# Attention: product with V four tile steps behind its exponential, five buffers for the parts, a head's last tile first in its step

**Profiler page.** How to read it: one execution, slowest core, us unless ns; L and a number is a source line. 1 busy time by engine, 2 the same in 40 slices (tenths; PEclk the granted TensorE clock), 3 DMA queues, 4 the chain that set the end, 5 groups by cost and what they waited for, 6 DMA issues and landing times.

```text
span 1276.3 us, 20214 instructions
## 1 busy us (share of the span) xinstructions
PE 1233.1 (97%) x7666; PEld 1128.8 (88%) x7666; DVE 624.1 (49%) x1254; ACT 531.0 (42%) x953; POOL 570.7 (45%) x411
## 2 busy tenths in 40 slices
PE   7999999999989999999999999999999999999998
PEld 6899999999868889999989998988999999899997
DVE  7888888888778112121212112125454536445443
ACT  6777787777752333233323334323221112112211
POOL 7999999999650635253343434444510101000000
PEclk8999999999989899999999999999999999999999
DMA  6545454544340433342434334353321102000000
GB/s 190 136 129 141 121 149 114 142 121 130 112 113 15 150 115 132 100 149 76 156 95 135 122 101 140 100 158 116 105 65 38 34 1 75 16 0 25 17 1 25
DMA packets 71408, 123.11 MB, mean 96 GB/s; under 512 B 11936, under 2 KB 30880, under 8 KB 71328
## 3 DMA queue, kind: packets, MB, share of 16 engines
q1 hardware_dynamic: 57856, 87.69, 24.0%
q0 software_dynamic: 6080, 19.93, 4.9%
q10 hardware_dynamic: 7392, 14.42, 3.0%
HBM read 82.43 MB, written 19.92 MB: 80 GB/s over the span
## 4 chain that ended last, share of the span: by engine, by line
PE 83%; POOL 6%; ACT 5%; DVE 3%; issue 2%; DMA 1%; ACTq 0%; DVEq 0%
PE h_ps L772 32%; PE y_ps L789 11%; PE y_ps L790 10%; PE y_ps L791 10%; PE o_acc L628 6%; POOL probs_lo L1476 3%; PE ring L579 2%; PE ring L592 2%; PE ring L580 2%; PE ring L593 2%; PE t_ps L750 2%; ACT probs_hi L888 1%; ACT qk_parts L896 1%; POOL region_a L1486 1%; ACT probs L880 1%
## 5 line engine op out<-in xcount | busy, mean ns | idle before, releaser
L772 PE MATMUL h_ps<-x_hi,region_a 128*128 128x384 f32 (+1 forms) x1408 | 338.8, 313 | 3.7 <-DVE x_lo L1368 3.7
L772 PEld LDWEIGHTS h_ps<-x_hi,region_a 128*128 128x128 f32 x1408 | 244.0, 189 | 9.4 <-DVE x_lo L1368 4.3
L1476 POOL TENSOR_TENSOR probs_lo<-probs,probs_hi 128x576 fp32r<-128x576 f32 x160 | 226.7, 1426 | 41.4 <-ACT probs_hi L888 41.2
L772 PE MATMUL h_ps<-x_lo,region_a 128*128 128x384 f32 (+1 forms) x704 | 218.7, 311 | 0.0
L1378 DVE SCALAR_TENSOR_TENSOR h_lo<-h_ps,h_hi 128x256 fp32r<-128x256 f32 (+1 forms) x128 | 62.6, 490 | 302.1 <-ACT h_hi L993 302.1
L996 ACT ACTIVATE h_hi<-act_out 128x384 fp32r<-128x384 f32 (+1 forms) x112 | 53.7, 480 | 305.9 <-DVE act_out L1389 305.9
L789 PE MATMUL y_ps<-region_b,h_hi 128*128 128x512 f32 x436 | 172.5, 396 | 1.5 <-DVE h_lo L1395 1.5
L791 PE MATMUL y_ps<-region_b,h_lo 128*128 128x512 f32 x436 | 170.8, 392 | 0.0
L790 PE MATMUL y_ps<-region_b,h_hi 128*128 128x512 f32 x436 | 170.8, 392 | 0.0
L1462 POOL TENSOR_TENSOR region_b<-stage,region_b 128x1024 fp32r<-128x1024 f32 x40 | 95.8, 2398 | 141.2 <-ACT region_b L869 141.1
L993 ACT ACTIVATE h_hi<-h_ps 128x256 fp32r<-128x256 f32 (+1 forms) x128 | 55.8, 437 | 237.7 <-PE h_ps L772 233.4
(11 more groups left out here) (241 smaller groups left out, 2408.2 us busy)
## 6 DMA issues: line engine op xcount, KB each, us to landing
stage<-in_moe_w SPq DMA_DIRECT2D x56, 512.0 KB, 3.7
qk_parts<-qk_parts SPq DMA_DIRECT2D x120, 160.0 KB, 2.5
qk_raw<-in_qk SPq DMA_DIRECT2D x32, 320.0 KB, 3.4
expert_rows<-rows_out ACTq DMA_DIRECT2D x8, 768.0 KB, 3.8
v_nat<-in_v SPq DMA_DIRECT2D x16, 320.0 KB, 3.3
early<-in_moe_w SPq DMA_DIRECT2D x16, 256.0 KB, 4.3
x_rows<-stage SPq DMA_DIRECT2D x16, 256.0 KB, 3.0
expert_rows<-rows_out ACTq DMA_DIRECT2D x8, 512.0 KB, 2.8
```

The source lines that it names most:

```text
L772: mm = pe.matmul(h_ps[:, c % 2, 0:width], wt, x[kind][:, cc, :], start=(n == 0), stop=(n == 3 * C - 1))
L1476: pool.tensor_tensor(probs_lo[:, m % 4, :], probs[:, m % 4, :], probs_hi[:, m % 4, :].bitcast(F32), ALU.subtract).then_inc(lo_done, 1)
```

**Starting point.**

| what | value |
|---|---|
| median of 3 runs | 1278.32 us (1275.55 to 1278.98) |
| the profiled execution: span | 1276.3 us |
| TensorE matmul busy | 1233.1 us (97%) |
| TensorE weight load busy | 1128.8 us (88%) |
| VectorE busy | 624.1 us (49%) |
| GpSimd busy | 570.7 us (45%) |
| ScalarE busy | 531.0 us (42%) |

**Task.**

```python
# q, k, v: (4, 8, 576, 64) f32, so 32 heads; tau = 0.02
scores = scale * np.matmul(q, k.transpose(0, 1, 3, 2))
thresh = np.max(scores, axis=-1, keepdims=True) - tau
scores = np.where(scores >= thresh, scores, -1000000000.0)
scores = scores - np.max(scores, axis=-1, keepdims=True)
attn = np.exp(scores)
attn = attn / (np.sum(attn, axis=-1, keepdims=True) + 1e-09)
return np.matmul(attn, v).astype(np.float32)
...
x = _moe_ref(x=x, **moe_kwargs)       # 2304 tokens, 8 experts, top 2
return _moe2_ref(x=x, **moe2_kwargs)  # 512 -> 2048 -> 512
```

**Change tried.** The product with V of a tile moves from step c+3 to step c+4 (`LAG`), and `probs_hi` and `probs_lo` get a fifth buffer; `probs` keeps four. The product of a head's last tile comes first in its step, ahead of both scores; the others stay behind them. ScalarE's copy of the head to `o_t` moves from the end of its step to the head of the next, ahead of that step's exponential, and `o_t` has one buffer instead of two. The step in which the first expert's tokens are counted stays step 162, written as a constant.

```diff
-    LAG = 3
+    LAG = 4
+    HELD_PROBS = LAG + 1
...
-        probs_hi = sb("probs_hi", [P, 4, S], F32R)
-        probs_lo = sb("probs_lo", [P, 4, S], F32R)
+        probs_hi = sb("probs_hi", [P, HELD_PROBS, S], F32R)
+        probs_lo = sb("probs_lo", [P, HELD_PROBS, S], F32R)
...
-        o_t = sb("o_t", [P, 2, SP])
+        o_t = sb("o_t", [P, SP])
...
-        FIRST_COUNTS_AT = TILES - 1 + LAG
+        FIRST_COUNTS_AT = TILES + 2
...
+            def values_product(i, m):
+
+                t, h = m % NT, m // NT
+                if not has(i, m, TILES, SL):
+                    return
+                wait(pe, lo_done, tile(i, m) + 1)
...
+                        for n, (values, weights) in enumerate(products):
+                            mm = pe.matmul(o, values[:, h % 2, t, 0:D + 1], weights[:, m % HELD_PROBS, half], start=(t == 0 and n == 0),
+                                           stop=(t == FULL and n == 1))
+                mm.then_inc(pv_done, 1)
+
             def slot(i, c):
                 j = c % NT
+                if (c - LAG) % NT == FULL:
+                    values_product(i, c - LAG)
                 if has(i, c + AHEAD, TILES, SL):
...
-                if has(i, c - LAG, TILES, SL):
...
+                if (c - LAG) % NT < FULL:
+                    values_product(i, c - LAG)
                 if tile(i, c) == FIRST_LOGITS_AT:
...
-                        wait(act, pv_done, tile(i, m) - 3)
-                        act.activation(probs_hi[:, m % 4, :], probs[:, m % 4, :], ACT.Copy).then_inc(hi_done, 1)
+                        wait(act, pv_done, tile(i, m) - HELD_PROBS + 1)
+                        act.activation(probs_hi[:, m % HELD_PROBS, :], probs[:, m % 4, :], ACT.Copy).then_inc(hi_done, 1)
+
+                if j == (FULL + LAG) % NT and has(i, c // NT - 1, NH, U):
+                    h = c // NT - 1
...
+                    wait(act, pv_done, tile(i, (h + 1) * NT))
+                    wait(act, o_turned, head(i, h))
+                    act.activation(o_t[0:D + 1, 0:S].rearrange("p (a n) -> p a n", a=2), o_acc[0:D + 1, :, 0:HALF],
+                                   ACT.Copy).then_inc(ot_out, 1)
                 if j == 2:
                     high_parts()
                 exponentials()
...
-                if j == 2 and has(i, c // NT - 1, NH, U):
-                    h = c // NT - 1
...
-                    wait(act, pv_done, tile(i, (h + 1) * NT))
-                    wait(act, o_turned, head(i, h) - 1)
-                    act.activation(o_t[0:D + 1, h % 2, 0:S].rearrange("p (a n) -> p a n", a=2), o_acc[0:D + 1, :, 0:HALF],
-                                   ACT.Copy).then_inc(ot_out, 1)
...
-                    pool.tensor_tensor(probs_lo[:, m % 4, :], probs[:, m % 4, :], probs_hi[:, m % 4, :].bitcast(F32),
+                    pool.tensor_tensor(probs_lo[:, m % HELD_PROBS, :], probs[:, m % 4, :], probs_hi[:, m % HELD_PROBS, :].bitcast(F32),
                                        ALU.subtract).then_inc(lo_done, 1)
```

More of the change, by code:

```diff
@@ L559, in _ @@
             pe.wait_ge(max_row_consts, 2)
+            def values_product(i, m):
[3 more added lines that the diff above has]
+                wait(pe, lo_done, tile(i, m) + 1)
+                if t == 0:
+                    wait(pe, v_split, head(i, h) + 1)
+                    wait(pe, ot_out, head(i, h))
+                if t == FULL:
+                    wait(pe, v_tail_done, head(i, h) + 1)
+                products = ((v_hi, probs_hi), (v_lo, probs_hi), (v_hi, probs_lo)) if t < FULL else ((v_lo, probs_hi), (v_lo, probs_lo))
+                for a in range(2):
+                    half = slice(a * HALF, a * HALF + HALF)
+                    o = o_acc[0:D + 1, a, 0:HALF]
+                    for n, (values, weights) in enumerate(products):
+                        mm = pe.matmul(o, values[:, h % 2, t, 0:D + 1], weights[:, m % HELD_PROBS, half], start=(t == 0 and n == 0),
+                                       stop=(t == FULL and n == 1))
+                mm.then_inc(pv_done, 1)
             def slot(i, c):
                 j = c % NT
+                if (c - LAG) % NT == FULL:
+                    values_product(i, c - LAG)
                 if has(i, c + AHEAD, TILES, SL):
@@ L662, in slot @@
                         mm = pe.transpose(ring[:, place("om", i, f), 0, t * (D + 2):t * (D + 2) + D + 1],
-                                          o_t[0:D + 1, h % 2, t * P:t * P + P], ident[0:D + 1, 0:D + 1])
+                                          o_t[0:D + 1, t * P:t * P + P], ident[0:D + 1, 0:D + 1])
                     mm.then_inc(o_turned, 1)
@@ L886, in high_parts @@
                         wait(act, freed, past("st", i, m))
-                        wait(act, pv_done, tile(i, m) - 3)
-                        act.activation(probs_hi[:, m % 4, :], probs[:, m % 4, :], ACT.Copy).then_inc(hi_done, 1)
+                        wait(act, pv_done, tile(i, m) - HELD_PROBS + 1)
+                        act.activation(probs_hi[:, m % HELD_PROBS, :], probs[:, m % 4, :], ACT.Copy).then_inc(hi_done, 1)
+                if j == (FULL + LAG) % NT and has(i, c // NT - 1, NH, U):
+                    h = c // NT - 1
+                    if head(i, h) == 0:
+                        act.wait_ge(consts_v, 2)
+                    wait(act, pv_done, tile(i, (h + 1) * NT))
+                    wait(act, o_turned, head(i, h))
+                    act.activation(o_t[0:D + 1, 0:S].rearrange("p (a n) -> p a n", a=2), o_acc[0:D + 1, :, 0:HALF],
+                                   ACT.Copy).then_inc(ot_out, 1)
                 if j == 2:
@@ L917, in slot @@
                     act.activation(pair_high, ring[:, place("xt", 0, p), :, :], ACT.Copy).then_inc(pair_hi, 1)
-                if j == 2 and has(i, c // NT - 1, NH, U):
-                    h = c // NT - 1
-                    if head(i, h) == 0:
-                        act.wait_ge(consts_v, 2)
-                    wait(act, pv_done, tile(i, (h + 1) * NT))
-                    wait(act, o_turned, head(i, h) - 1)
-                    act.activation(o_t[0:D + 1, h % 2, 0:S].rearrange("p (a n) -> p a n", a=2), o_acc[0:D + 1, :, 0:HALF],
-                                   ACT.Copy).then_inc(ot_out, 1)
                 if j == 1 and has(i, c // NT, NH, U):
@@ L1452, in _ @@
             pool.memset(max_cols[:, :, 0:D + 2].bitcast(F32), 0.0)
-            pool.memset(o_t[:, :, :], 0.0).then_inc(consts_v, 1)
+            pool.memset(o_t[:, :], 0.0).then_inc(consts_v, 1)
             pool.wait_ge(consts_v, 2)
```

**Forecast.** It took TensorE as the engine to keep fed in attention. Low-part waits -10, copy waits -5, PSUM buffer waits +2 and later routing +1.5 gave -11.5 us, from 1278.3 to 1267 us, between 1257 and 1278.

**Effect.** Change in run time: +0.30%.

The changed kernel takes 1280.92 us (median of 20 runs, 1277.26 to 1282.73), the kernel before beside it on the same chips 1276.78 us (20 runs, 1273.82 to 1279.25). The ratio is 1.0030 with a 95% interval of 1.0023 to 1.0037: slower by 0.3%. The profiled execution of after has a span of 1279.2 us (1276.3 before).

What follows compares the result with a forecast made beforehand.

Steps and rivals of the forecast that it cites:

- 10 of the 17.1 us: Attention's product with V: of TensorE's 17.1 us of weight-load waits for GpSimd's low parts, some 10 us would go.
- the 5.3 us: Between heads in attention: TensorE's matmul waits for ScalarE's copy of the finished head, 5.3 us, would go almost wholly.
- GpSimd had too little room: Attention: GpSimd has only 8 us in 100 left and waits for high parts, so not all 17.1 us go.
- waits for the ring of PSUM buffers: Attention: some of the room won would come back as waits for PSUM buffers, say 2 us.
- The wait of ScalarE: Attention: waiting for the last product before the exponential starves GpSimd 0.4 us per head; about 1286 us; slower by over 0.3%: 0.13.
- The end of the stage: After attention's last tile: last product, copy and turning follow the counting matmuls, so routing starts about 1.5 us later.

**Why the prediction was wrong.**

The forecast was 1267 us, 11.5 less than the 1278.3 then on record. Measured were 1280.9 us, 4.1 more than the 1276.8 of the kernel before beside it.

**The waits that were to go, went.** The prediction expected 10 of the 17.1 us that TensorE's weight loads waited for GpSimd's low parts to go, and nearly all of the 5.3 us in which a head's first product waited for the copy of the head before it. Measured between 60 and 400 us, the first fell to 0.9 us and the second left the list of waits. That GpSimd had too little room to let the first go wholly was wrong, too careful.

**The step that failed is the size of what comes back:** "some of the room comes back as waits for the ring of PSUM buffers, say 2 us". It was a guess without a row under it. Measured between 60 and 360 us, TensorE's weight loads for the two kinds of scores waited 16.1 + 7.0 us after and 1.6 + 6.5 before, so 15.0 us came back where 2 were forecast, and the idle time ahead of all weight loads was 26.3 us before and 27.6 after.

The main cause of the outcome is this. A head is five steps, and its scores, its turned scores (those that the exponential reads) and the finished head that is turned take the places of the ring, three PSUM buffers, one after another. Moving four of a head's five products one step back leaves the fourth step without a product behind its turned scores. The next turned scores need the place that exponential and mask of the fourth tile give free. In one head that took from 207.51 to 209.22, 1.71 us (exponential 0.65, mask 0.82, and the gaps), and TensorE has ten small matmuls (0.61 us) and one set of scores (0.62) to do meanwhile, 1.23 us; before, a product of 0.80 us stood there too. With 0.05 us from the end of the mask to the start of the waiting scores, TensorE so stands about 0.54 us in the fourth step of nearly every head, in place of the 0.40 us that this step lost on average before, and a head takes 10.69 us, 10.59 before. Behind the mask lies a second link: a copy and the division of the finished head (0.22 + 0.17 + 0.19 + 0.49 us) free the place for the next head's first scores at 210.50. Both links take 3.0 us, and up to those scores TensorE has about 2.56 us of work, where before it had 3.36.

The runs show this chain and its two links. With the missing product put ahead of the waiting scores, the wait for the mask went away and 12.8 us of waiting for the division came; the kernel stayed at 1281.2 us. With half the fourth tile's mask left out, 0.30 us less in each head, the fourth step fell by 0.28 us and the fifth rose by 0.25; the kernel took 1279.4 us. A division shortened alone left the two steps at 4.27 us together, 4.30 in the change. Only mask and division shortened together took them to 4.00 us and the kernel to 0.9979 of the one before, where the change alone stood at 1.0030. And with the buffers and the copy of the change but the first two tiles left three steps behind, so that the empty place fell into a head's first step, a head took 10.51 us and the kernel 1277.4 us beside 1277.2 before (ratio 1.0011, 1.0000 to 1.0022).

**The wait of ScalarE** for the last product ahead of the exponential was the forecast's way to a slower kernel. It is there (5.9 us between 60 and 360 us), but the fourth tile's exponential starts on average 0.33 us after the start of its last matmul, as those of the first, second and fifth tiles do, and it was 0.42 before. In the fastest of the runs that wait was longer, 10.2 us. It cost nothing that these runs show.

**The end of the stage** was to cost 1.5 us, because the last product of the stage now follows the matmuls that count the first expert's tokens. The mechanism was right, and it cost 0.74 us: the row numbers of the first expert came 4.87 us later than before, the counts 4.13.

The sign of such a chain in a trace is a gap that repeats. The Trainium skill says in "Perfetto Trace Analysis", section "Optimization Strategy", that a gap which repeats on the engine that should be saturated can mean that there is not enough SBUF or PSUM for the next tile. This case's trace agrees: the fourth step takes 2.29 or 2.30 us in 21 of the 23 heads that were measured, and the waiting scores start 0.05 us (mean) after the mask that frees their place has ended. The ring has three places in both kernels, so here it was the order of the matmuls that made them too few.

Open is how the 4.1 us split up exactly. A head lost 0.09 us, about 3 us in 32 heads, and the tail 0.74; the last heads, in which other matmuls use the ring too, lost more than the others. In the two profiled spans the difference is 2.9 us, since the stages behind took back 2 us, which single executions cannot tell from their scatter. Nothing was run on the last heads or the tail by themselves.

**What to carry to other kernels.**

Before a consumer is moved further behind its producer, look at what its matmuls cover where they stand now: a product behind a set of scores is also the time in which another engine empties a PSUM place. Count, from the last matmul into a place to the next one that wants a place, the work left on TensorE against the chain that frees it; one wait that vanishes and another that appears at the same total can be that chain. And where shortening one link only moves the wait to the next consumer, test the links in pairs.

**What the runs showed of the hardware.**

Half the columns did not halve the mask. With half of the fourth tile's mask left out, the two sizes stand side by side (60 to 360 us):

```profile
L1171 DVE SCALAR_TENSOR_TENSOR probs<-ring,threshold,probs 128x576 f32<-128x576 f32 x109 | 88.8, 814 | 27.1 <-ACT probs L888 27.1
...
L1171 DVE SCALAR_TENSOR_TENSOR probs<-ring,threshold,probs 128x288 f32<-128x288 f32 x27 | 14.0, 517 | 9.1 <-ACT probs L888 9.1
```

576 columns take 0.814 us and 288 take 0.517, so 0.30 us go where 0.37 were expected. As an estimate from these two, if the rest is even over the columns, about 0.22 us of each instruction do not depend on them. "VectorE: DVE Perf Modes" of the Trainium skill (section "The TRN2 errata — SBUF-src ops pay a fixed extra latency per instruction") gives a fixed part of about 150 cycles at 0.96 GHz and one cycle for each element of a two-operand fp32 add; by that, as an estimate for the mask, which is another operation and reads one operand from PSUM, 0.76 and 0.46 us. The trace agrees on the difference of 0.30 us, and both its times are 0.06 us longer.
